# Attention values as stationary column halves under streamed probabilities, key sums partly added on GpSimd, outputs turned one pair later

**Trace summary.** The page is one execution under the profiler, slowest core; times in us unless marked ns, Lnnn a source line. Parts: engine busy times, 40 slices in busy tenths (PEclk is TensorE's granted clock), DMA queues, the critical chain, the costliest instruction groups (busy, mean ns, idle before and its releaser), DMA issues.

```text
span 1097.8 us, 19231 instructions
## 1 busy us (share of the span) xinstructions
PE 1042.8 (95%) x6723; PEld 877.2 (80%) x6724; DVE 511.8 (47%) x968; ACT 334.6 (30%) x533; POOL 202.1 (18%) x134
## 2 busy tenths in 40 slices
PE   7999999999997898999899968999999999999998
PEld 4777778778775786888688756999989999899997
DVE  5556564754553627422732564343434444244332
ACT  3224334233313315312521542322323222232222
POOL 0001242241421506200710455010100101000000
PEclk9999999999999899999999997999999999999999
DMA  3213152151238616411731444010100100000000
GB/s 91 57 50 130 35 145 84 46 184 44 61 103 276 232 60 225 148 57 38 253 129 38 142 155 144 1 29 30 30 29 0 29 29 29 29 1 1 30 1 29
DMA packets 57672, 88.41 MB, mean 81 GB/s; under 512 B 30608, under 2 KB 30608, under 8 KB 57616
## 3 DMA queue, kind: packets, MB, share of 16 engines
q1 hardware_dynamic: 47808, 65.35, 19.0%
q10 hardware_dynamic: 6768, 12.32, 3.3%
q0 software_dynamic: 3040, 9.96, 2.8%
HBM read 67.68 MB, written 19.94 MB: 80 GB/s over the span
## 4 chain that ended last, share of the span: by engine, by line
PE 67%; issue 20%; POOL 6%; DVE 2%; DMA 2%; ACT 1%; SPq 1%; ACTq 1%; POOLq 0%; DVEq 0%
PE ps L837 19%; PE ps L850 18%; PE ps L612 9%; POOL wparts L402 6%; PE ps L520 4%; PE ps L587 2%; PE ps L789 2%; PE ps L478 2%; PE ps L635 2%; PE ps L528 2%; PE ps L490 1%; PE ps L470 1%; PE ps L481 1%; PE ps L822 1%; PE ps L533 1%
## 5 line engine op out<-in xcount | busy, mean ns | idle before, releaser
L837 PE MATMUL ps<-th,wparts 128*128 128x384 f32 x768 | 198.2, 339 | 4.5 <-ACT orow L1072 3.0
L850 PE MATMUL ps<-wparts,gh 128*128 128x512 f32 x576 | 179.4, 392 | 0.0
L837 PEld LDWEIGHTS ps<-th,wparts 128*128 128x128 f32 x768 | 142.1, 190 | 12.8 <-issue 3.8
L766 PE MATMUL ps<-wparts,xh 128*128 x368 | 118.2, 403 | 13.3 <-DVE xl L1331 10.5
L837 PE MATMUL ps<-tl,wparts 128*128 128x384 f32 x384 | 130.2, 339 | 0.0
L789 PE MATMUL ps<-wparts,hh 128*128 x352 | 114.0, 406 | 8.0 <-issue 4.5
L850 PEld LDWEIGHTS ps<-wparts,gh 128*128 128x128 f32 x576 | 106.6, 188 | 18.3
L850 PE MATMUL ps<-wparts,gl 128*128 128x512 f32 x288 | 113.7, 395 | 0.0
L1417 DVE TENSOR_SCALAR act_g<-act_g 128x384 f32<-128x384 f32 x96 | 34.5, 359 | 168.7 <-ACT act_g L1061 168.7
L402 POOL TENSOR_TENSOR wparts<-stage,wparts 128x1024 fp32r<-128x1024 f32 x32 | 89.3, 2804 | 112.6 <-ACT wparts L900 112.5
L612 PE MATMUL ps<-vbuf,probT 128*128 128x65 f32 (+1 forms) x896 | 106.2, 264 | 0.0
(11 more groups left out here) (189 smaller groups left out, 1466.6 us busy)
## 6 DMA issues: line engine op xcount, KB each, us to landing
stage<-weights SPq DMA_DIRECT2D x52, 512.0 KB, 4.8
stage_first<-weights SPq DMA_DIRECT2D x28, 512.0 KB, 4.8
xs<-x_sorted ACTq DMA_DIRECT2D x24, 256.0 KB, 2.7
y_slots<-yrow ACTq DMA_DIRECT2D x23, 256.0 KB, 2.1
kraw<-kT SPq DMA_DIRECT2D x16, 288.0 KB, 3.0
qraw<-qT SPq DMA_DIRECT2D x16, 288.0 KB, 4.1
out<-orow SPq DMA_DIRECT2D x18, 256.0 KB, 2.1
vbuf<-v_main SPq DMA_DIRECT2D x32, 128.0 KB, 2.5
```

The costliest lines, as they stand in the source:

```text
L766: mm = nc.tensor.matmul(ps[:, half, :], x[:, c, :], wparts[:, at], start=c == 0 and x is xh and part == 0, stop=c == DC - 1 and x is xl)
L837: mm = nc.tensor.matmul(ps[:, H_B[f % 2], 0:GN], wparts[:, at:at + P], x[:, r, c, :], start=c == 0 and x is th and part == 0, stop=c == DC ...
L850: mm = nc.tensor.matmul(ps[:, j, :], x[:, f % RING, P * j:P * j + P], wparts[:, at:at + D], start=f == 0 and x is gh and part == 0, stop=f ...
```

**Old kernel.**

| what | value |
|---|---|
| time, median of 3 runs | 1098.97 us |
| profiled execution, its own time | 1099.52 us |
| span of the profiled execution | 1097.8 us |
| mean granted TensorE clock | 0.984 |
| TensorE busy (matmuls) | 1042.8 us, 95% |
| VectorE / ScalarE / GpSimd busy | 511.8 / 334.6 / 202.1 us |
| `weigh`, main blocks: matmul records, busy | 896, 106.2 us |
| chain that ended last, TensorE's share | 67% |

**Task.**

```python
B, H, S, D = (4, 8, 576, 64)
scores = q @ k.T / sqrt(D), with -1e9 above the diagonal     # per batch and head
a = exp(scores - scores.max(-1)); a /= a.sum(-1) + 1e-09
local = a @ v
q_p = where(q > 0, q, exp(q) - 1) + 1
mem_out = (q_p @ M_prev) / (q_p @ z_prev + 1e-06)
g = 1 / (1 + exp(-beta))
x = g * mem_out + (1 - g) * local        # rows of 8 * 64 = 512 numbers
# then: expert = argmax(x @ w_gate); y = gate * relu(x @ w1[e]) @ w2[e]
# then: out = elu(y @ w_in) @ w_out, on 2304 rows
```

**Patch.** Values become the stationary operand. For each key block, the 64 value columns of head 0 stand in one half of TensorE's columns and those of head 1 in the other (`ps[half(h)]` is the output), and the probabilities stream past them, so the output has head dimensions on the partitions and queries along the free axis: queries 0 to 383 in `weigh_front`, 384 to 575 in `weigh_rest`. The row sums come from a block of 32 columns of ones; GpSimd first adds the key blocks 1 to 3 to block 0 in `keysum`, except for the last pair, where TensorE sums all blocks. ScalarE copies outputs and sums to SBUF, TensorE turns them back (`rows_of_front`, `rows_of_rest`) and VectorE scales them into `xrow`. Both heads of a pair are weighed and turned in the turn of the next pair. The new buffers lie in three of the four slots of `stage`, so during attention the weight pieces pass through the one slot left, and the last three pieces of batch 3 are loaded once the last pair is turned. The copies for the routing (`hold`) move from a batch's first pair to its second.

```diff
+    KEYS_AT = (0, S, 2 * S - P, 3 * (S - P))
...
+        spare1, spare2, spare3 = (stage[0][:, u, :] for u in range(1, STAGES))
+        outT, sums = spare1[:, 0:QT * P], spare1[:, QT * P:QT * P + 3 * P]
+        keysum = spare2[:, 0:2 * (S - P)].rearrange("p (h q) -> p h q", h=2)
+        tailT = spare2[:, 2 * (S - P):2 * (S - P) + 2 * TAIL].rearrange("p (r q) -> p r q", r=2)
+        qphi = spare3[:, 0:QT * P]
+        vtail = spare3[:, QT * P:QT * P + 2 * HD].rearrange("p (r d) -> p r d", r=2)
+        mzbuf = spare3[:, QT * P + 2 * HD:QT * P + 2 * HD + 2 * COLS].rearrange("p (r x) -> p r x", r=2)
...
-            vbuf = sb(p1, "vbuf", [P, 2, 2, QT - 1, COLS])
+            vbuf = sb(p1, "vbuf", [P, 2, 2, QT - 1, HD])
...
-                probT = sb(scores, "probT", [P, 3, UNITS - 1, BANK])
+                probT = sb(scores, "probT", [P, 2, 2, (UNITS - 1) * BANK])
...
+        B_FRONT, B_REST = B_OUT, B_OUT + 1
+        LG = B_REST, FREE
...
+        def attended(r, h, j, first, last):
+            return probT[:, r, h, KEYS_AT[j] + first - P * j:KEYS_AT[j] + last - P * j]
...
+                    if prev and m:
+                        sp.wait_ge(w_lo[(m - 1) % 2], (b - 1) * 2 + (m - 1) // 2 + 1)
+                        load_weights(b - 1, m, 0, 0)
                 if prev:
                     store_routed(b - 1)
-                for u in range(STAGES):
...
+                    sp.wait_ge(w_lo[1], b * 2)
...
+            sp.wait_ge(rows_rest, B * PB)
+            for u in range(1, STAGES):
+                load_weights(B - 1, u, 0, u)
...
-            def add_memory(b, m, h):
...
+            def add_memory(b, m):
+                pair = b * PB + m
+                pool.wait_ge(memx_done, pair + 1)
+                pool.wait_ge(fin_done, pair + 1)
+                at = xrow[:, :, P * m:P * m + P]
+                nc.gpsimd.tensor_tensor(at, at, memx[:, m % 2, :, :], ALU.add).then_inc(x_done, 1)
+                pool.wait_ge(x_done, pair + 1)
+            def add_keys(b, m):
+                pair, r = b * PB + m, m % 2
+                pool.wait_ge(p_done, (pair + 1) * UNITS)
+                if pair:
+                    pool.wait_ge(rest_done, pair)
+                own_keys = probT[:, r, :, P:S]
+                for j in range(1, QT - 1):
+                    at = keysum[:, :, P * (j - 1):]
+                    nc.gpsimd.tensor_tensor(at, own_keys if j == 1 else at,
+                                            probT[:, r, :, KEYS_AT[j]:KEYS_AT[j] + S - P * j],
+                                            ALU.add).then_inc(keys_added, 1)
+                    pool.wait_ge(keys_added, pair * 3 + j)
+
...
+                    last = (b if m else b - 1, (m - 1) % PB)
+                    if m or prev:
+                        add_keys(*last)
+                    if prev and m == PB - 1:
+                        scatter(b - 1)
+                    if prev:
+                        weights_low(b - 1, (b - 1) * (2 * MATRIX), 0, (m,), 0)
+                        pool.wait_ge(w_lo[m % 2], b * 2 + m // 2 - 1)
+                    if m or prev:
+                        add_memory(*last)
...
             def unit_tail(b, m, prev):
 
                 r = m % 2
-                if m or prev:
-                    pe.wait_ge(fin_done, (b * PB + m) * 2 - 1)
+                if b * PB + m > 1:
+                    pe.wait_ge(fin_front, b * PB + m - 1)
+                if prev and m == 2:
+                    pe.wait_ge(lg_copied, b)
...
+            def weigh_front(b, m):
 
                 pair, r = b * PB + m, m % 2
-                slot = h * (1 + r)
...
+                pe.wait_ge(ld_v[r], loads(b, m) * 32)
+                pe.wait_ge(p_done, (pair + 1) * UNITS)
+                if pair:
+                    pe.wait_ge(fin_done, pair)
+                for j in range(3):
+                    for h in range(2):
+                        mm = nc.tensor.matmul(ps[half(h), B_FRONT, P * j:FRONT], vbuf[:, r, h, j, :],
+                                              attended(r, h, j, P * j, FRONT), start=j == 0, stop=j == 2)
+                mm.then_inc(front_done, 1)
+            def weigh_rest(b, m, more_units):
+                pair, r = b * PB + m, m % 2
+                if more_units:
+                    pe.wait_ge(p_done, (pair + 1) * UNITS + 2)
+                for j in range(QT - 1):
+                    for h in range(2):
+                        nc.tensor.matmul(ps[half(h), B_REST, 0:S - FRONT], vbuf[:, r, h, j, :],
+                                         attended(r, h, j, FRONT, S), start=j == 0, stop=False)
+                for h in range(2):
+                    nc.tensor.matmul(ps[half(h), B_REST, MAIN - FRONT:S - FRONT], vtail[half(h), r, :],
+                                     tailT[half(h), r, :], start=False, stop=True)
+                pe.wait_ge(front_copied, pair + 1)
+                if more_units:
+                    pe.wait_ge(keys_added, (pair + 1) * 3)
+                key_tiles = 1 if more_units else QT - 1
+                for j in range(key_tiles):
+                    for i in range(j, QT - 1):
+                        if more_units and i:
+                            of_keys = keysum[:, :, P * (i - 1):P * i]
                         else:
-                            u, at = ((1, P * (i - 1)), (2, P * (i - 2)), (2, S - 2 * P + P * (i - 3)), (2, 0))[j - 1]
...
+                            of_keys = probT[:, r, :, KEYS_AT[j] + P * (i - j):KEYS_AT[j] + P * (i - j) + P]
+                        nc.tensor.matmul(ps[GROUP * i:GROUP * i + GROUP, B_FRONT, 0:2 * P]
+                                         .rearrange("p (h q) -> p h q", h=2), onesf[:], of_keys,
+                                         start=j == 0, stop=j == (0 if more_units else i))
+                for j in range(key_tiles):
+                    for h in range(2):
+                        of_keys = keysum[:, h, FRONT:S - P] if more_units else attended(r, h, j, MAIN, S)
+                        nc.tensor.matmul(ps[GROUP * h:GROUP * h + GROUP, B_FRONT, 2 * P:2 * P + TAIL], onesf[:],
+                                         of_keys, start=j == 0, stop=False)
+                for h in range(2):
+                    mm = nc.tensor.matmul(ps[GROUP * h:GROUP * h + GROUP, B_FRONT, 2 * P:2 * P + TAIL],
+                                          onesf[half(h), :], tailT[half(h), r, :], start=False, stop=True)
+                mm.then_inc(rest_done, 1)
+            def rows_of_front(b, m):
+                pe.wait_ge(rest_copied, b * PB + m + 1)
+                for i in range(3):
+                    nc.tensor.transpose(ps[:, B_REST, P * i:P * i + P], outT[:, P * i:P * i + P], ident[:])
+                for h in range(2):
+                    nc.tensor.transpose(ps[:, B_FRONT, P * h:P * h + P], sums[:, P * h:P * h + P], ident[:])
+                nc.tensor.transpose(ps[:, B_FRONT, 2 * P:2 * P + TAIL], sums[0:TAIL, 2 * P:3 * P],
+                                    ident[0:TAIL, 0:TAIL]).then_inc(rows_front, 1)
+            def rows_of_rest(b, m):
+                pe.wait_ge(denom_in, b * PB + m + 1)
+                for i in range(2):
+                    at = FRONT + P * i
+                    mm = nc.tensor.transpose(ps[:, B_FRONT, P * i:P * i + P], outT[:, at:at + P], ident[:])
+                mm.then_inc(rows_rest, 1)
 
...
                 if older:
-                    if prev and m in (2, 3):
-                        pe.wait_ge(lg_copied if m == 2 else rank_copied, b)
-                    weigh(*last, 1, (0, 1), last[1] > 0 or prev)
+                    weigh_front(*last)
                 if behind:
+                    if prev and m == 3:
+                        pe.wait_ge(rank_copied, b)
                     maxima(b, m + 1, 0)
                 unit(b, m, 1, prev)
                 if older:
-                    weigh(*last, 1, (2,), prev)
+                    weigh_rest(*last, True)
                 if behind:
                     maxima(b, m + 1, 1)
                 unit(b, m, 2, prev)
                 if behind:
                     maxima(b, m + 1, 2)
                 if older:
-                    if prev and m == 2:
...
+                    rows_of_front(*last)
                 if behind:
                     maxima(b, m + 1, 3)
-                weigh(b, m, 0, (2, 3, 4), prev)
+                if older:
+                    rows_of_rest(*last)
                 if behind:
-                    memory(b, m + 1)
+                    memory(b, m + 1, prev and m == 2)
 
             def routing_pair(b, m, last):
 
                 unit(b, m, 0, True)
                 unit_tail(b, m, True)
-                weigh(*last, 1, (0, 1), True)
+                weigh_front(*last)
                 pe.wait_ge(memx_done, b * PB + 2)
                 turn_pair(b - 1, (0, 1))
                 unit(b, m, 1, True)
+                weigh_rest(*last, True)
                 pe.wait_ge(xt_copied, (b - 1) * QT + 2)
                 turn_pair(b - 1, (2, 3))
```

(120 more changed lines are left out.)

159 lines of the change are left out of this document (63 added, 96 removed).

**Predicted.** TensorE was taken to set the pace. In us, 12 saved less 4.5, 3, 3 and 1 left about nothing to 2; with fewer weight-load drains, 3 saved was likeliest: 1096 us, range 1083 to 1116.

**Effect.** Run time went up by 7.8%.

The kernel after the change takes 1186.38 us (median of 4 runs, 1179.40 to 1191.23) against 1099.30 us; the ratio is 1.0784, interval 1.0748 to 1.0820. It is slower by 87 us where 3 us less had been forecast. The profiled execution took 1179.40 us, with a span of 1177.7 us, 79.9 us more than before.

A forecast was written before the change was run, and what follows sets the result against it.

The forecast's parts named there:

- the cost of the weight loads: After the last pair: late loads of weights fall into a stretch with DMAs 0.76 busy, perhaps 1 us.
- The held copies: In three routing pairs the held copies come later, about 1 us each, 3 us in the sum.
- The waits for row maxima: Memory matmuls wait for the last row maximum, now only partly covered by two turns: 0.3 us a pair, 4.5 us in all.
- The last pair: Laid bare before the last routing, with all key sums on TensorE, copies and turns: about 3 us more.
- GpSimd's additions: in time for the sums: GpSimd's additions of key blocks should finish before the sums are wanted; no cost was put on them.
- The saving on TensorE: Weighing a pair: 6.5 us removed, 5.7 us added, so 0.8 us less a pair, 12 us over 15 pairs.
- The column halves overlap: Two heads in separate column halves stream together: front 1.4 us, rest 1.5 us a pair.
- The turns of outputs and sums: Turns of 128 columns on TensorE at 0.275 us each, seven and a half a pair: 2.1 us.
- fewer weight loads between small blocks: Wide blocks avoid the drain of weight loads between small ones: some further saving, bringing the likeliest to 3 us saved.
- The strongest rival: Column halves do not overlap: 3 to 4 us a pair more, about 1150 us; no own chance, 0.35 for slower overall.
- the waits, which by the prediction would alone end at 1103 us: New TensorE waits alone, short of column halves failing to overlap, would end at 1103 us; no own chance given.

The follow-up runs named there:

- milder order: Changed kernel with early loads and later routing turns, plus maxima 2 between halves of the third score unit, maxima 3 before turned outputs: 1139.16 us, ratio 1.0376.

**Why the prediction was wrong.**

**The main cause.** The change made the kernel 87 us slower because its schedule left TensorE waiting, and because TensorE's clock fell as it idled more; the weighing itself became cheaper. The largest single cause is one weight load that stands too late in its queue: issued first, it leaves the changed kernel at 1154.56 us instead of 1186.38 us. In the profiled executions the attention grew by 79.4 us. Waits of TensorE grew by 61.7 us, from 8.6 to 70.3. The cheaper weighing gave back about 22 us, an estimate from the pairs of batch 0. The remaining 40 us or so is the difference, and it fits the clock. Before, the granted clock was 1.00 in every stretch up to 320 us. After, its shortfall from 1.00 over the first 400 us sums to 48 us, which is 96 us at the lower of the two levels and at most 48 us of matmul time lost. Over the whole span the mean clock of 0.948 instead of 0.984 makes some 44 us. The split between waits and clock is such a sum, not a measurement of its own.

**The wait that was missed: ScalarE behind a late weight piece, 25.7 us of waits.** The prediction put the cost of the weight loads at about 1 us, for the last pieces in the busy DMA stretch after the attention, and had no term for the pieces that pass through the one slot during the attention. With one slot, the piece is issued behind the load of values, which waits for this pair's weighing, while ScalarE wants the piece in the middle of the same pair. The exponentials and the copies that the turned outputs need stand behind it. Once ScalarE waited 10.04 us for a piece. Issuing the load first made the changed kernel 27 to 32 us faster (1154.56 us), although other waits grew and only 17.2 us of waits were saved in all. The same late load put alone into the kernel before cost 95 to 110 us (1193.93 and 1208.97 us), and with the load early there it cost nothing (1098.97 us, interval of the ratio 0.9991 to 1.0031). The late loads of the last three pieces, which the prediction did price, were part of that kernel and cost nothing measurable in it.

**The clock, which stood nowhere in the sum.** The prediction added waits at face value. In the kernel before TensorE is hardly ever idle in this stage and the clock is 1.00. Filling two of the new waits with discarded matmuls made the changed kernel 24 us faster, to 1162.27 us, and raised the clock from 0.91 to 1.00 and from 0.83 to 0.96 in the stretches at 80 and 120 us. Waits of about 1 us a pair put into the kernel before, 14.0 us more in all, made it 27 us slower (1127.79 us) with its old matmul shapes. In these comparisons a microsecond of TensorE's idle time cost between 1.6 and about 2 us. That idle time suffices for a lower clock is shown; what exactly brings the clock down stays open. One variant fell to half clock after a stretch in which the trace shows no wait over 0.73 us. Discarded matmuls in the short waits of another took 10 us off its waits and gained nothing. So the new, narrower shapes may well have a part in it.

**The held copies, sized at 1 us each.** These are VectorE's copies of a batch's rows for the routing, which the change moved to a later pair; the prediction gave 1 us for each of three pairs, without a working. The waits were 4.3 us each, 12.9 us. The three VectorE operations ahead of the copies run beside GpSimd's additions and take 4.5 us where they take 1.96 us without them, which is 2.5 of the 4.3 us. Routing turns put behind the next scores and the rest of the weighing took another 22 us off (1132.78 us, with the early loads).

**The waits for row maxima, sized at 4.5 us.** The step named only the wait of the memory matmuls, 0.3 us a pair; it was 0.65 us in batch 0, 7.6 us in all and 1.5 us more where the rank matmuls come first. The waits ahead of the second and third block of maxima (6.2 us together) and ahead of the fourth (6.0 us) were overlooked. Part of the weighing used to stand ahead of the fourth block and of the memory matmuls, and hid VectorE there.

**The last pair, sized at 3 us.** Its weighing and turns have no other pair's work beside them. The waits there were 4.8 us, of which 3.74 us for VectorE's scaled rows of the pair before, and summing all key blocks on TensorE took about 1.2 us more than in other pairs: some 6 us.

**GpSimd's additions: in time for the sums, but not free.** Read as a question of whether they finish before TensorE wants them, the step held: no wait for them shows in the changed kernel. But beside them three VectorE operations take 4.54 instead of 1.96 us. With the blocks of maxima put closer together, this cost so much that leaving the additions out made the kernel 16.5 us faster (1166.51 to 1149.99 us), although TensorE then summed all key blocks; in a milder order leaving them out changed nothing (1139.16 and 1139.29 us).

**The saving on TensorE was right in kind and too small.** The column halves overlap: two heads' front takes 1.45 us (1.4 forecast) and the rest 1.71 us (1.5). With the heads one after the other instead of in turns, a kernel took 14 us more, and the front 2.21 instead of 1.52 us. The turns of outputs and sums take about 1.4 us, not 2.1: the prediction halved a row of 32 records as two records to each turn, while a timeline shows 8 records for 8 turns; the 32 were those of two routings. In batch 0, at full clock, a pair takes 16.75 us with 1.21 us of waits, 15.54 us of work, against 17.02 us before: 1.5 us saved where 0.8 had been counted, 22 us over 15 pairs. What the prediction hoped to gain beside this, from fewer weight loads between small blocks, was not measured by itself. The strongest rival that was named, column halves that do not overlap and a time of about 1150 us, is ruled out. The loss came another way, through the waits, which by the prediction would alone end at 1103 us, 7 us over its likeliest case.

No version tried beats the kernel before. The best, with early loads and later routing turns, takes 1132.78 us, ratio 1.0324 (1.0301 to 1.0348).

**What to carry to other kernels.**

When a change takes work off an engine that is always busy, list what that work was hiding, wait by wait, and give each one the duration of what it now waits for; then price the idle time with the clock as well, since here it cost nearly twice its length. When a buffer shrinks from four slots to one, follow the order of the queue that fills it and of the engine that empties it: a load behind the wrong wait, in front of an engine that works in order, cost 95 to 110 us where the same slot filled early cost nothing. Count records for each instruction in the timeline before dividing a group's time by them.

**What the hardware showed.**

- VectorE operations on SBUF stretched beside GpSimd's float32 additions: 0.45 to 1.00 us, 0.76 to 1.99 us, 0.75 to 1.55 us. A reduction of 1024 columns that reads PSUM kept its 1.23 us beside such an addition (at 26.98 us in the changed kernel).
- Matmuls with 64-column stationary blocks of two heads, in turns on the two halves of the columns and on the same 128 rows, run side by side: 1.52 us for 12 records against 2.21 us when each head's follow one another. The Trainium skill tells the same of column tiles (TensorE: Matmul & The Clock Gate, "Measured speedup vs the span model"), for blocks of 32 columns.
- Four such 32-column blocks of ones, 256 float32 columns streamed past each, took about 0.45 us together.
- Little idle time sufficed for a lower clock: with waits of about 1 us in a pair of 17 to 18 us put into the kernel before, stretches of 40 us were granted 0.91 instead of 1.00.
